# Large weight loads issued from ScalarE's queue, v loads ahead of k's swap, and two groups of products placed later

## The diff under test

SyncE no longer loads w_out, w3, w1 and w2 in window 0 (but for the last half row block of w2): ScalarE issues them between its own instructions, 8 loads of w3, 4 of w_out and 8 of w1 and w2. In each round of window 0 SyncE then loads the v of the next head (h + 1, where it was h), ahead of the following swap of k. In the first round (h = -1) TensorE runs the transposes of w3 for the next round, and only then all of the first round's w34 products, which stood between the score tiles. In window 3 the last u product of half 1 moves from its slot to the front of the last slot; the helpers that split a slot's jobs no longer need the pv jobs first.

```diff
+        if b == B - 1:
+            held = ("u", 1, KX - 1)
+            for jobs in plan.values():
+                if held in jobs:
+                    jobs.remove(held)
+            plan[LAST].insert(0, held)
...
     def sp_start(sp):
...
         sp_load_v(sp, 0, 0)
-        sp_load_w3(sp, 0)
         wait_all(sp, ready(0, *head_jobs(0)))
         sp_load_qk(sp, 1)
-        for n in range(4):
-            sp_load_wo(sp, n)
...
     def sp_first_window(sp):
...
             sp_load_qk(sp, h + 2)
-            if h > 0:
-                sp_load_next_v(sp, 0, h)
-            if h < H - 1:
-                sp_load_w3(sp, h + 1)
-            if h == 0:
-                sp_load_w(sp, 0)
-            if h < 2 * KX - 1:
-                sp_load_w(sp, h + 1)
-        sp_load_next_v(sp, 0, H + 1)
+            sp_load_next_v(sp, 0, h + 1)
...
     def pe_first_window(pe):
...
-            w34(h + 1, 0, 0, KF // 2)
+            if h >= 0:
+                w34(h + 1, 0, 0, KF // 2)
             scores(at + 5)
-            w34(h + 1, 0, KF // 2, KF)
+            if h >= 0:
+                w34(h + 1, 0, KF // 2, KF)
             transpose(at + 1)
             scores(at + 6)
             transpose(at + 2)
-            w34(h + 1, 1, 0, KF // 2)
-            job("w3t", h + 2, 0)
-            w34(h + 1, 1, KF // 2, KF)
+            if h < 0:
+                job("w3t", h + 2, 0)
+                w34(h + 1, 0, 0, KF)
+                w34(h + 1, 1, 0, KF)
+            else:
+                w34(h + 1, 1, 0, KF // 2)
+                job("w3t", h + 2, 0)
+                w34(h + 1, 1, KF // 2, KF)
...
     def act_first_window(act):
...
         act_split_qk(act, 0, 0)
         act_split_qk(act, 0, 1)
+        act_load_w3(act, 0)
+        act_load_wo(act, 0)
         for name in head_jobs(0):
             act_job(act, 0, name)
+        for n in range(1, 4):
+            act_load_wo(act, n)
...
             job("w3t", h, 1)
+            if 0 <= h < H - 1:
+                act_load_w3(act, h + 1)
+            if h == 0:
+                act_load_w(act, 0)
+            if 0 <= h < 2 * KX - 1:
+                act_load_w(act, h + 1)
             w(h, 2)
```

More of the change, by code:

```diff
@@ L343, in split_jobs @@
     def split_jobs(jobs):
-        sums = [job for job in jobs if job[0] == "pv"]
-        assert jobs[:len(sums)] == sums
-        return sums, jobs[len(sums):]
+        return [job for job in jobs if job[0] == "pv"], [job for job in jobs if job[0] != "pv"]
     def tile_there(b, s):
@@ L447, in sp_store_u, with act_load_w3, act_load_wo @@
                      u_sb[:, m % 2, :]).then_inc(u_stored[m % 2], 16)
[L449 to L457, removed]
+    def act_load_w3(act, i):
+        act.dma_start(w3_row[:, :], w3[i * P:(i + 1) * P, :]).then_inc(w3_landed, 16)
+    def act_load_wo(act, n):
+        act.dma_start(wo_raw[:, 2 * n:2 * n + 2, :],
                      w_out[2 * n * P:2 * (n + 1) * P, :].rearrange("(t p) n -> p t n", p=P)).then_inc(wo_landed[n], 16)
@@ L465, in sp_start, with act_load_w @@
         sp_load_v(sp, 0, 0)
-        sp_load_w3(sp, 0)
         wait_all(sp, ready(0, *head_jobs(0)))
         sp_load_qk(sp, 1)
-        for n in range(4):
-            sp_load_wo(sp, n)
-    def sp_load_w(sp, n):
+    def act_load_w(act, n):
         src, to = (w1, w1_raw) if n < KX else (w2, w2_raw)
         cols = slice(0, FF if n < 2 * KX - 1 else FF // 2)
-        sp.dma_start(to[:, n % KX, cols], src[n % KX * P:(n % KX + 1) * P, cols]).then_inc(w_landed[n], 16)
+        act.dma_start(to[:, n % KX, cols], src[n % KX * P:(n % KX + 1) * P, cols]).then_inc(w_landed[n], 16)
     def sp_first_window(sp):
@@ L1060, in act_window @@
                 act_exp(act, b, s + 1)
-            late = act_jobs(act, b, sums[1:], late)
+            late = act_jobs(act, b, [job for job in jobs[1:] if job in sums], late)
             if sums and tile_there(b, s - 2):
                 act_pt_hi(act, b, s - 2)
-            late = act_jobs(act, b, others if sums else jobs[1:], late)
+            late = act_jobs(act, b, [job for job in jobs[1:] if job not in sums], late)
             if t in (3, 4) and head_there(b, h + 2):
```

## The computation

```python
scores = scale * np.matmul(q, k.transpose(0, 1, 3, 2))      # B 4, H 8, S 576, D 64
thresh = np.max(scores, axis=-1, keepdims=True) - tau
scores = np.where(scores >= thresh, scores, -1000000000.0)
attn = np.exp(scores - np.max(scores, axis=-1, keepdims=True))
attn = attn / (np.sum(attn, axis=-1, keepdims=True) + 1e-09)
x = np.matmul(attn, v)                                      # to (2304, 512)
x = ((x @ w1) * (x @ w2) @ w3) @ w_out                      # w1, w2: 512x1024, w3: 1024x1024, w_out: 1024x512
h = x @ w_in                                                # 512x2048
out = (h * (1.0 / (1.0 + np.exp(-h)))) @ w_out2             # 2048x512
```

## Baseline

| what | value |
|---|---|
| time, median of 3 runs | 1064.74 us (1062.88 to 1066.52) |
| profiled execution: its own time, span | 1067.92 us, 1066.1 us |
| TensorE matmul (PE) busy | 1033.7 us, 97% |
| TensorE weight load (PEld) busy | 984.0 us, 92% |
| VectorE (DVE) busy | 703.5 us, 66% |
| ScalarE (ACT) busy | 601.4 us, 56% |
| GpSimd (POOL) busy | 571.7 us, 54% |
| mean busy share of the DMA engines' hardware queue | 24.6% |
| chain that ended last | PE 87%, issue 3%, DVE 3%, DMA 2%, SPq 2%, ACT 2% |

### One profiled run, no edit

How to read it: one execution, slowest core, us unless ns; L and a number is a source line. 1 busy time by engine, 2 the same in 40 slices (tenths; PEclk the granted TensorE clock), 3 DMA queues, 4 the chain that set the end, 5 groups by cost and what they waited for, 6 DMA issues and landing times.

```text
span 1066.1 us, 20746 instructions
## 1 busy us (share of the span) xinstructions
PE 1033.7 (97%) x6960; PEld 984.0 (92%) x6960; DVE 703.5 (66%) x1626; ACT 601.4 (56%) x1213; POOL 571.7 (54%) x840
## 2 busy tenths in 40 slices
PE   5999998999999999999999999999999999999998
PEld 4998988999999999999999899989998999889997
DVE  5889896767767777767677442455667665776542
ACT  5677776666667666566566433444455444554432
POOL 5667676656657656566666421334444444444342
PEclk9999998999999999999999999999999999999999
DMA  6233422122131211212120021242213421241201
GB/s 195 82 95 110 107 59 57 38 58 51 36 75 30 61 49 41 58 41 58 47 63 19 24 80 43 72 149 80 79 49 122 146 68 51 80 138 42 79 21 59
DMA packets 112007, 74.97 MB, mean 70 GB/s; under 512 B 64544, under 2 KB 96288, under 8 KB 111904
## 3 DMA queue, kind: packets, MB, share of 16 engines
q1 hardware_dynamic: 111904, 73.66, 24.6%
HBM read 55.05 MB, written 9.44 MB: 60 GB/s over the span
## 4 chain that ended last, share of the span: by engine, by line
PE 87%; issue 3%; DVE 3%; DMA 2%; SPq 2%; ACT 2%; POOL 1%; DVEq 0%; POOLq 0%; ACTq 0%
PE acc_ps L675 18%; PE tr_ps L802 15%; PE sc_ps L829 11%; PE acc_ps L687 10%; PE sc_ps L604 7%; PE tr_ps L618 6%; PE acc_ps L657 6%; PE acc_ps L829 5%; PE acc_ps L633 3%; PE acc_ps L714 3%; PE acc_ps L642 1%; DVE uo_lo L1430 1%; PE acc_ps L659 1%; DMA uo_raw<-u_dram 1%; PE acc_ps L637 1%
## 5 line engine op out<-in xcount | busy, mean ns | idle before, releaser
L1551 POOL TENSOR_SCALAR prob<-prob,row_inv,p_add 128x576 f32<-128x576 f32 (+1 forms) x160 | 132.8, 830 | 122.7 <-DVE row_inv L1233 122.7
L675 PE MATMUL acc_ps<-x_hi,w_hi 128*128 128x288 f32 x512 | 157.1, 307 | 6.2 <-DVE x_f L1251 2.8
L1681 POOL TENSOR_TENSOR g_lo<-gate,g_hi 128x384 fp32r<-128x384 f32 x96 | 103.3, 1087 | 106.0 <-ACT g_hi L1116 106.0
L675 PE MATMUL acc_ps<-x_lo,w_hi 128*128 128x288 f32 x512 | 151.6, 296 | 0.0
L675 PE MATMUL acc_ps<-x_hi,w_lo 128*128 128x288 f32 x512 | 151.4, 296 | 0.0
L1218 DVE SCALAR_TENSOR_TENSOR prob<-sc_ps,thresh,prob 128x576 f32<-128x576 f32 (+1 forms) x160 | 129.6, 810 | 20.1 <-ACT prob L877 19.2
L1110 ACT ACTIVATE gate<-h_sb 128x384 f32<-128x384 f32 x96 | 50.6, 527 | 163.0 <-DVE h_sb L1444 163.0
L1204 DVE TENSOR_REDUCE neg_max<-sc_ps 128x1 f32<-128x576 f32 (+1 forms) x160 | 120.0, 750 | 29.5 <-PE sc_ps L604 29.5
L1444 DVE TENSOR_TENSOR h_sb<-tr_ps,part_sb 128x384 f32<-128x384 f32 x96 | 53.2, 554 | 120.7 <-PE tr_ps L802 120.6
L877 ACT ACTIVATE prob<-sc_ps,neg_max 128x576 f32<-128x576 f32 (+1 forms) x160 | 119.3, 745 | 6.1 <-DVE neg_max L1204 5.3
L604 PE MATMUL sc_ps<-k_st,q_st 128*128 128x288 f32 x640 | 120.5, 312 | 2.0 <-ACT k_st L915 1.3
(11 more groups left out here) (131 smaller groups left out, 2825.7 us busy)
## 6 DMA issues: line engine op xcount, KB each, us to landing
w_f<-in_moe_w_in_dram SPq DMA_DIRECT2D x48, 256.0 KB, 4.4
wo_f<-in_moe_w_out_dram SPq DMA_DIRECT2D x24, 512.0 KB, 3.8
k_st<-k_st SPq DMA_DIRECT2D x62, 144.0 KB, 2.5
u_dram<-u_sb SPq DMA_DIRECT2D x32, 144.0 KB, 1.7
out_dram<-o_sb SPq DMA_DIRECT2D x18, 256.0 KB, 2.3
qk_nat<-in_q_dram SPq DMA_DIRECT2D x32, 128.0 KB, 2.2
qk_nat<-in_k_dram SPq DMA_DIRECT2D x32, 128.0 KB, 2.4
v_raw<-in_v_dram SPq DMA_DIRECT2D x32, 128.0 KB, 2.2
```

What stands on the lines that cost most here:

```text
L675: last = nc.tensor.matmul(acc[:, 0:HALF], w[:, kt, m * P:(m + 1) * P], x[:, kt, cols], start=(kt == 0 and w is hi and x is x_hi), stop=(kt ...
L1551: nc.gpsimd.tensor_scalar(p, p, row_inv[0:m, s % 2:s % 2 + 1], p_add[0:m, :], ALU.mult, ALU.add).then_inc(normed, 1)
L1681: nc.gpsimd.tensor_tensor(g_lo[g % 2][:, quarter, :], gate[:, quarter, :], g_hi[g % 2][:, quarter, :].bitcast(F32), ALU.subtract).then_inc ...
```

## Timing with the edit

The edit cost 1.2% of the run time.

The changed kernel takes 1077.89 us (median of 4 runs, 1075.16 to 1080.16) beside 1064.14 us for the kernel before: a ratio of 1.0125, with a 95% interval of 1.0095 to 1.0156. It is slower by 13.75 us. The two profiled executions have spans of 1066.1 and 1076.8 us, 10.7 us apart.

A forecast was written before the change was run, and what follows sets the result against it. TensorE was taken to bound the kernel, with gains mainly in the first 180 us. The terms 5.5 + 2.5 + 2.5 + 2.5 + 1 - 1.5 summed to 12.5 us, giving 1052.2 us, range 1044 to 1060.5 us.

The forecast's parts named there:

- TensorE is the bound, and what can be won lies in the first 180 us: Whole kernel: TensorE hardly waits after window 0, so gains lie in the first 180 us and, in small part, the last seam.
- held u product: Last window: the moved u product fills some of TensorE's 2.0 us of waits for x_lo, a gain of 1 us.
- The waits for late v: Window 0: loading v earlier removes TensorE's 7.9 us wait for GpSimd's p_rem; 5.5 us counted, as VectorE sets the pace.
- The end of window 0: Earlier v shortens the first dense product's 2.8 us wait and restores most of 3.4 us lost to low clock; 2.5 us each.
- The first head's products later: Start: the first head's products waited 3.1 us for wo_lo; tiles now run in that time, a gain of 2.5 us.
- ScalarE's 20 issues: ScalarE, busy 14.70 of 20 us, has room for the issues, but each can hold back an exponential; a loss of 1.5 us.
- The strongest way to the other side: Issues at 0.6 us delay exponentials, each head by 1.5 to 2 us; start held up: 1069 us; slower by over 0.3%: 0.05.

## Review

### Why the prediction was wrong

The main cause of the measured outcome is the moment at which the blocks (the row blocks of the weights w3, w1 and w2, up to 512 KB each) now move. It acts in window 0, the first stage, in which the attention of batch 0 runs in rounds, one for each head. ScalarE issues up to 1 MB of blocks about 0.1 to 0.5 us ahead of SyncE's loads of the next head's q and k (84.69 and 85.08 us, against 85.17), so q and k land in a median of 5.6 us instead of 2.4. ScalarE meets the split of q before a tile's exponential in its program and stands there for 3.1 us a head (18.6 us over six), and the mask, the PSUM bank (TensorE's result memory for a tile) and TensorE's next scores wait behind it. After the longer stalls TensorE also works at a lower clock for some us: the granted clock was 0.53 and 0.62 from 96 to 98 and 98 to 100 us. A round takes 19.3 us instead of 17.1; of the 13.5 us that six rounds lost, 5.6 are idle time of TensorE and 7.8 are longer durations of the same 776 matmuls, of which the lower clock makes up some 2.6 us by an estimate from its mean (0.96 instead of 0.98) and the rest stays open. Moving only those issues behind the wait for q, on the same queue, took the changed kernel from 1077.89 to 1058.68 us; leaving the issues where they are and cutting their bytes to an eighth (a quarter for one of them) gave 1057.39 us; and moving only those loads to ScalarE's queue in the kernel before gave 1083.84 us, against 1064.07 us beside it.

The Trainium skill, "DMA: Bandwidth & Descriptors", section "Issuing engines are not separate DMA queues", says that DMAs started by different engines run on the same 16 DMA engines and interleave, and that a second issuer saves only its sequencer's time. The runs agree: with the blocks on ScalarE's queue just ahead of q and k these landed in 5.6 us, with few bytes at that same place in 2.5 us, and with all the bytes on that same queue, but issued later, in 2.4 us.

Step by step. The mark is the start of the transposes of a head's remainder (the 64 of 576 keys beyond four blocks of 128), which TensorE runs once a round:

- TensorE is the bound, and what can be won lies in the first 180 us: right. With all blocks back on SyncE and the first head's products in their old place, the early v (v's loads a head earlier) and the held u product together gave 1050.50 us against 1064.07 us.
- The waits for late v, counted at 5.5 of 7.9 us, since VectorE would set the pace: the mechanism was right, the limit was not needed. With all blocks back on SyncE and the first head's products in their old place, six rounds took 94.9 us instead of 102.6, a gain of 7.7 us, and VectorE did not hold TensorE back: over 40 to 150 us TensorE was busy 109.56 of 110 us, VectorE 101.82.
- The end of window 0, counted at 2.5 us for the dense product's wait and 2.5 us for the clock: right even in the slow kernel. From the seventh mark to the first of the next window it took 30.0 us instead of 36.5, and the granted clock of the stretch from 160 to 180 us was 1.00 instead of 0.83. The prediction did not see that the change would lose clock in the rounds, where the mean from 40 to 150 us fell from 0.98 to 0.95.
- The first head's products later, counted as a gain of 2.5 us: wrong in its sign. With all blocks on SyncE, the later place brought the first mark 3.1 us later (39.03 against 35.96 us), and the times, each taken beside its own kernel before, are some 2.3 us apart (1053.46 and 1050.50 us), a difference with overlapping intervals. In their old place the products had filled the time in which the next scores wait for a bank: with them gone from there TensorE waited 4.0 us for VectorE's mask instead of 0.7, where it had waited 3.2 us for wo_lo. That is nearly even; what tips it is that the granted clock from 8 to 40 us was 0.89 instead of 0.95, about 1.9 us by an estimate from these two, and that the products, now in one piece, had waits of their own (0.9 us for w_lo).
- ScalarE's 20 issues, counted as a loss of 1.5 us: this is the step that failed. In the rounds the issues cost little: with their bytes cut, six rounds took 95.6 us, against 94.7 us with all blocks on SyncE, so at most 0.9 us. The bytes were put at nothing. The prediction looked at the moment at which v moved, and never asked the same of the blocks: before, SyncE's program order had put them behind q, k and v. All block loads on ScalarE's queue against all on SyncE's is 1077.89 against 1053.46 us; taking each beside its own kernel before, 1.25% slower against 1.1% faster, about 25 us.
- The strongest way to the other side named the delayed exponentials, which is what the trace shows, and 1069 us; but it had the issues as their cause, at about 0.6 us each (they took 0.35 to 0.57) and 1.5 to 2 us a head, where the delay came from q's landing, at 3.1 us a head (up to 3.5), and it left out the lower clock behind it.
- The held u product (one dense product of the last window, moved to the front of the last slot), counted at 1 us: from the second window to the end the changed kernel takes 888.3 us instead of 890.9, and two waits of TensorE there, 1.5 us for pt_lo and 1.4 us for ab_f, are gone. The three waits for x_lo, 2.0 us, which I had meant it to fill, are all still there. It was not run by itself, so the 2.6 us are read from the traces and not shown by an experiment.

The first mark is 6.4 us later in the changed kernel. With only the start's loads put back on SyncE it came 2.8 us earlier; there too the blocks had gone out ahead of the second head's q and k, which landed in 5.1 us instead of 2.3. Another 3.1 us (39.03 to 35.96 us) came with the products in their place. The 0.7 us left over (39.69 to 39.03 us) lies between the traces of two kernels that differ only in the loads of the rounds, and two kernels with the same start had their first marks up to 1.0 us apart, so these shares are good to about 1 us.

### What to carry to other kernels

A second queue takes away the order that one queue gave for nothing. Before a large load is moved to another issuer, find the small loads that stood ahead of it, and who waits for them; then issue the large one at a moment when those have landed, for instance behind a wait for them that the new issuer has anyway. A wait of one engine is not idle time to be filled from anywhere: work that stands between two tiles may be hiding the wait for a PSUM bank, and moving it away to hide another wait can cost more than it gives. And a stall of TensorE is to be priced with what follows it: here, of 13.5 us lost in six rounds, only 5.6 were idle time.

### What was not expected of the hardware

- A load of q or k (128 KB and a remainder of 16 KB) landed in a median of 2.4 us, and in 5.6 us (up to 6.4) with 1 MB from the other queue issued just ahead; the blocks themselves landed in 5.0 us (w3) and 6.3 us (w1, w2) there, in 3.9 and 5.1 us when the same queue issued them behind q and k, and in 3.8 and 4.8 us from the one queue of the kernel before. Nothing got faster for being on a second queue.
- An issue on ScalarE's queue took 0.35 to 0.57 us, but ScalarE's instruction stream ran on meanwhile: the load issued from 84.69 to 85.04 us lies beside an exponential from 84.26 to 85.00 and a cast from 84.88 on. With the bytes taken out, the 15 issues of the rounds cost at most 0.9 us: 95.6 us for six rounds, against 94.7 with all of them on SyncE.
- After the longer stalls of TensorE the same twelve products took 2.59 us instead of 1.44, at a granted clock of 0.53 and 0.62 over the two stretches of 2 us that hold most of them. Over the six rounds the same matmuls took 7.8 us longer in all, more than the 5.6 us of added idle time; the lower clock makes up some 2.6 us of it by an estimate from its mean.
